# Row-split output and logit products, and the transposed keys taken out of PSUM by ScalarE in two of three frames

**Profile.** The page is one execution under the profiler, slowest core; times in us unless marked ns, Lnnn a source line. Parts: engine busy times, 40 slices in busy tenths (PEclk is TensorE's granted clock), DMA queues, the critical chain, the costliest instruction groups (busy, mean ns, idle before and its releaser), DMA issues.

```text
span 562.4 us, 9126 instructions
## 1 busy us (share of the span) xinstructions
PE 488.3 (87%) x3296; PEld 444.3 (79%) x3296; DVE 373.5 (66%) x640; ACT 270.6 (48%) x435; POOL 42.8 (8%) x48
## 2 busy tenths in 40 slices
PE   0429997998999405999999999999999999999995
PEld 0228876887999404999999999798998998988985
DVE  2588799579633513777777777777775787568751
ACT  5998757463222503666666666333334333243312
POOL 2000000000000387000000000000002000020002
PEclk9959999799999655999999999999999999999999
DMA  8960000000000147766667666333233333330001
GB/s 325 421 264 2 1 1 1 2 1 0 2 2 2 36 157 258 259 198 193 188 186 218 212 194 207 93 112 112 85 106 119 103 95 113 84 113 0 1 1 58
DMA packets 22175, 63.64 MB, mean 113 GB/s; under 512 B 2928, under 2 KB 4464, under 8 KB 22128
## 3 DMA queue, kind: packets, MB, share of 16 engines
q1 hardware_dynamic: 20592, 58.27, 32.4%
q0 software_dynamic: 1536, 4.74, 2.2%
HBM read 58.27 MB, written 4.74 MB: 112 GB/s over the span
## 4 chain that ended last, share of the span: by engine, by line
PE 76%; DVE 8%; DMA 5%; issue 4%; POOL 3%; SPq 2%; ACT 1%; DVEq 0%; POOLq 0%; ACTq 0%
PE banks L1134 15%; PE banks L1132 15%; PE banks L1133 15%; PE banks L1142 7%; DMA vv<-v_rows 4%; PE banks L1143 3%; PE banks L983 3%; PE banks L1003 3%; PE banks L1002 3%; POOL rows_by_slot L369 3%; PE banks L971 2%; PE banks L974 2%; PE banks L935 2%; PE banks L1036 1%; PE banks L1013 1%
## 5 line engine op out<-in xcount | busy, mean ns | idle before, releaser
L855 DVE TENSOR_TENSOR w_lo<-raw_early,w_hi 128x768 fp32r<-128x768 f32 x84 | 79.9, 956 | 30.7 <-ACT w_hi L530 29.7
L575 ACT ACTIVATE g_hi<-g_all 128x512 fp32r<-128x512 f32 x48 | 30.3, 632 | 118.4 <-DVE g_all L908 118.4
L530 ACT ACTIVATE w_hi<-raw_early 128x768 fp32r<-128x768 f32 x84 | 70.3, 843 | 33.3 <-PE banks L1143 32.8
L1132 PE MATMUL banks<-w_hi,g_hi 128*128 128x384 f32 x192 | 65.1, 339 | 0.5 <-DVE g_lo L910 0.5
L1134 PE MATMUL banks<-w_hi,g_lo 128*128 128x384 f32 x192 | 65.0, 339 | 0.0
L1133 PE MATMUL banks<-w_lo,g_hi 128*128 128x384 f32 x192 | 64.9, 338 | 0.0
L1142 PE MATMUL banks<-h_hi_lo,w_hi 128*128 128x448 f32 x192 | 63.9, 378 | 1.1 <-DVE h_hi_lo L871 1.0
L910 DVE TENSOR_TENSOR g_lo<-g_all,g_hi 128x512 fp32r<-128x512 f32 x48 | 33.2, 692 | 44.2 <-ACT g_hi L575 44.2
L1132 PE MATMUL banks<-ys_hi,w_hi 128*128 128x512 f32 x144 | 56.1, 390 | 1.2 <-DVE ys_lo L885 1.2
L1134 PE MATMUL banks<-ys_hi,w_lo 128*128 128x512 f32 x144 | 57.1, 397 | 0.0
L1133 PE MATMUL banks<-ys_lo,w_hi 128*128 128x512 f32 x144 | 56.8, 394 | 0.0
(11 more groups left out here) (170 smaller groups left out, 1019.2 us busy)
## 6 DMA issues: line engine op xcount, KB each, us to landing
raw_early<-weights SPq DMA_DIRECT2D x84, 384.0 KB, 3.7
raw_late<-weights SPq DMA_DIRECT2D x28, 384.0 KB, 3.1
xq<-q_rows SPq DMA_DIRECT2D x3, 776.0 KB, 16.7
xq<-rows_by_slot SPq DMA_DIRECT2D x12, 194.0 KB, 4.4
kk<-k_rows SPq DMA_DIRECT2D x3, 768.0 KB, 18.0
vv<-v_rows SPq DMA_DIRECT2D x3, 768.0 KB, 19.3
aa<-a_re_rows SPq DMA_DIRECT2D x2, 768.0 KB, 10.7
th<-a_im_rows SPq DMA_DIRECT2D x2, 768.0 KB, 12.1
```

The source lines that it names most:

```text
L530: A(wh[:, slot, :], raw[slot], ACT.Copy).then_inc(w_hi, 1)
L575: A(gh[:, c % GBUF, :], gg[:, c % GBUF, :], ACT.Copy).then_inc(g_hi, 1)
L855: TT(wl[:, slot, :], raw[slot], wh[:, slot, :].bitcast(F32), ALU.subtract).then_inc(w_lo, 1)
L1132: MM(o, lhsT=whi, rhs=mhi, start=first, stop=False)
```

**Timings so far.**

| what | before |
|---|---|
| time, median of 3 (lowest to highest) | 563.51 us (563.39 to 563.84) |
| profiled execution: its time, its span | 564.38 us, 562.4 us |
| PE, PEld busy over the span | 488.3 us (87%), 444.3 us (79%) |
| DVE, ACT busy over the span | 373.5 us (66%), 270.6 us (48%) |
| kT out of PSUM by DVE (L692), 45 to 175 us | 21 times, mean 687 ns |
| qT out of PSUM by ACT (L464), 45 to 175 us | 21 times, mean 591 ns |
| output products L1002, L1003, whole span | 192 records each, 271 and 279 ns |
| logits L1036, 45 to 175 us | 48 records, mean 243 ns |

**Reference program.**

```python
for t in range(S):
    ar, ai = (a_re_n[:, :, t, :, None], a_im_n[:, :, t, :, None])
    new_re = ar * S_re - ai * S_im
    new_im = ar * S_im + ai * S_re
    kv = np.einsum('bhd,bhe->bhde', k[:, :, t], v[:, :, t])
    S_re, S_im = (new_re + kv, new_im)
    y[:, :, t] = np.einsum('bhd,bhde->bhe', q[:, :, t], S_re)
...
logits = x @ w_gate                       # 1536 x 384 by 384 x 8
expert_idx = np.argmax(logits, axis=1)
...                                       # experts of capacity 384, relu, then the gate weight
h = x @ w_in
g = np.maximum(h, 0.0) + alpha * np.minimum(h, 0.0)
return (g @ w_out).astype(np.float32)
```

**Change tried.** Each output product and each logit product becomes two, one for the rows 0 to 63 of its result and one for the rows 64 to 127: the stationary operand is 64 columns instead of 128, and the moving operand is streamed for each half. In the second and third frame the copy of the transposed keys out of PSUM moves from VectorE to ScalarE, where it stands right behind the copy of the queries.

```diff
+        ROW_HALVES = (slice(0, P // 2), slice(P // 2, P))
...
+            def k_evacuate(f, g):
+                act.wait_ge(scored, KT_FREE + 8 * f + (g + 1 - 2))
+                A(kT[:, g % 2, :], TRK[0:DP, :], ACT.Copy).then_inc(k_out, 1)
...
                 if f < NF and step >= 2:
                     q_evacuate(f, s)
+                    if f >= 1:
+                        k_evacuate(f, s)
...
             def k_evacuate(f, g):
+                if f >= 1:
+                    return
                 dve.wait_ge(transposed, 8 * f + (g + 1))
...
                 for i in range(G4):
                     h = g % 2 * G4 + i
-                    o = YB[:, h * D:(h + 1) * D]
-                    MM(o, lhsT=sc[:, g % 2, i * P:(i + 1) * P], rhs=v(i), start=True, stop=False)
-                    x = MM(o, lhsT=qT[:, g % 4, i * P:(i + 1) * P], rhs=w[:, b * UW + h * D:b * UW + (h + 1) * D],
-                           start=False, stop=True)
+                    for r in ROW_HALVES:
+                        MM(YB[r, h * D:(h + 1) * D], lhsT=sc[:, g % 2, i * P + r.start:i * P + r.stop], rhs=v(i),
+                           start=True, stop=False)
+                    for r in ROW_HALVES:
+                        x = MM(YB[r, h * D:(h + 1) * D], lhsT=qT[:, g % 4, i * P + r.start:i * P + r.stop],
+                               rhs=w[:, b * UW + h * D:b * UW + (h + 1) * D], start=False, stop=True)
...
                 for k in range(KB):
-                    x = MM(LB[:, o:o + E], lhsT=xT[:, t % 2, k * P:(k + 1) * P], rhs=wgate[:, k, :],
-                           start=(k == 0), stop=(k == KB - 1))
+                    for r in ROW_HALVES:
+                        x = MM(LB[r, o:o + E], lhsT=xT[:, t % 2, k * P + r.start:k * P + r.stop], rhs=wgate[:, k, :],
+                               start=(k == 0), stop=(k == KB - 1))
```

**Effect.** Run time went down by 2.3%.

| | before | after |
|---|---|---|
| time, median | 563.45 us (562.80 to 563.84, 4 runs) | 550.45 us (550.15 to 551.39, 4 runs) |
| span of the profiled execution | 562.4 us | 548.3 us |

The ratio is 0.9773 (95% interval 0.9756 to 0.9790): 13.0 us faster. The forecast was 553.5 us in a range of 549.0 to 558.5, a gain of 10.

The account below looks back on a forecast made before the run. TensorE was taken to bound the third frame and about half of each of the first two, with VectorE and ScalarE on the chain between frames. Terms 4 + 4.5 + 2 + 1.5 - 2 = 10 us gave 553.5 us, between 549.0 and 558.5.

Parts of the forecast that it names:

- The third frame's products: Output products of all eight groups of the third frame, where TensorE is always busy: 0.5 us saved per group, 4 us.
- the logits: A tile's logits as twelve halves at 37 ns take 0.44 us instead of 0.59; twelve tiles give about 2 us.
- the first frame: Output products of some five first-frame groups on the chain, 0.5 us each; with four of the second, 4.5 us.
- the second frame's products: Output products of some four second-frame groups, 0.5 us saved each; with five of the first, 4.5 us.
- the key copies: VectorE loses 16 copies, 1.5 to 2 us won; later ScalarE copies before TensorE, output's included, cost 2 us.
- The price of a half product: Output half records priced like the state update's, 37 ns each, 1.18 to 1.35 us a group; 0.5 us saved taken.
- The strongest way to slower: Halves accumulating into one region do not overlap, each near 111 ns: 30 us more, or 590 us; slower had 0.05.

**Why the prediction came out right, with terms that were not.**

**The direction and the cause were right.** The cause is the split of the output products. With it alone the kernel took 551.67 us, against 563.58 us for the kernel before beside it; with the key copies alone it took 564.77 us, no difference from before. It pays where TensorE has no gaps: with only the third frame's output products split the kernel was 6.1 us faster, with only the first frame's it was not faster at all (ratio 0.9994, 0.9974 to 1.0015).

**That the sum came close is partly luck.** The forecast was a gain of 10 us and the gain was 13, but the terms missed both ways. The third frame's products gave 5.5 us for a forecast of 4, the logits 0.6 for 2, the first frame nothing for 2.5, the second frame's products about 2.8 for 2, the key copies about 1 us where the forecast had a small loss on balance (1.5 won, 2 lost), and about 1.7 us of the profiled difference is a shorter stretch at half clock, which was no term at all.

**The price of a half product was too high.** The forecast priced the split products by the state update, which already had this form, at 37 ns a half record, and rounded down to 0.5 us saved per group. The records came out at 29 ns, a group at 0.97 us instead of 1.89 us in the same place, and a group with its update at 1.53 us instead of 2.48 (2.40 us in the other such groups). The third frame, all changes together, got 6.1 us shorter (37.21 to 31.12 us) where 4 us for products and about 2 us for logits had been forecast; of this the products are 5.5 us (37.21 to 31.73 us with nothing else split), the logits 0.6 us. Four of its eight groups have no state update behind them and saved less, 0.65 us each (1.72 to 1.07 us).

**Why halves are cheap: they run beside each other.** With the same half products issued eight for the upper rows and then eight for the lower, a half record cost 58 ns instead of 29 and the kernel took 560.8 us instead of 550.45. A full record before cost 111 ns (two start every 0.222 us). So a half costs half of a whole if its neighbour is of the same half, which saves nothing (1.80 us for a group without a state update, 1.72 us before), and a quarter if it is of the other (1.07 us). The strongest way to slower, that halves accumulating into one region would not overlap, did not happen: they alternate between two regions at 29 ns. This is what the Trainium skill says in "TensorEngine Tiling (Array Packing)", section Key Properties: different tiles can load weights and multiply in parallel. These runs agree, 29 ns against 58 ns.

**The first frame's part was wrong.** About 2.5 us were forecast from five groups of the first frame, which were taken to be on the chain. They gave nothing. The profile before does show TensorE busy 12.00 of 12 us from 45 to 57 us, but its sums for the next decay started there 0.17 us behind the end of the product of VectorE that they need (49.84 + 1.74 = 51.58 us). VectorE was as close to being the pace as TensorE. Before:

```profile
49.84 1.74 DVE L637 TENSOR_TENSOR lr<-lr,t 128x1536 f32<-128x1536 f32 x1
...
51.75 0.90 PE L942 MATMUL banks<-lr,ones 128*112 128x384 f32 x2
```

In the kernel after TensorE waits 1.25 us at the same place,

```profile
50.48 1.75 DVE L644 TENSOR_TENSOR lr<-lr,t 128x1536 f32<-128x1536 f32 x1
...
52.28 0.90 PE L951 MATMUL banks<-lr,ones 128*112 128x384 f32 x2 [1.25 <-DVE lr L644]
```

and starts these sums at 52.28 us. It came to the wait in front of the second frame 1.2 us earlier (92.17 us, 93.40 before) and left it 0.26 us earlier (96.18, 96.44 before), as that wait ends with ScalarE's own chain (logarithms, then the copies of queries, keys and output).

**The second frame gave more than forecast, partly by the clock.** It got 6.7 us shorter where some 2 us for products and 1.5 to 2 us for the key copies had been forecast. In both profiles TensorE's granted clock fell to half (1.2 GHz) behind the long wait between the frames (3.04 us before, 4.01 us after). Before, it stayed at half for some 6.7 us of dense work (97.5 to about 104.2 us); after, for some 3.3 us (96.3 to about 99.6 us):

```profile
94.00:105.00 11.00, 8.82 (x119) 7.57 (x120) 6.06 (x8) 9.55 (x13) 0.00 (x0) 0.84 0.01 3
```

The missing share of clock over 94 to 105 us is 0.31 x 11 = 3.4 us before and 0.16 x 11 = 1.8 us after: about 1.7 us of the 6.7 by the profiled executions. This part is not shown to come from the change. The kernel with only the third frame's products split, the same as before up to there, also had 0.84, and its second frame took 50.00 us. With no stretch at half clock in the second frame, that frame took 48.41 us with its products whole and 45.63 us with them split, so the split is worth 2.8 us there. The rest, about 2 us, goes with the key copies, which lengthen the wait ahead of it by 1.0 us; it is a difference of single executions and no more than an estimate.

**The key copies: both sides near what was forecast, and they cancel alone.** The wait for ScalarE grew by 1.0 us (3.04 to 4.01), as forecast; with products and logits split and the copies left on VectorE it stayed at 3.04 us. With nothing but the copies moved, the first frame ended 0.7 to 1.3 us later and the second was about 1.1 us shorter beyond the clock's share; the kernel was the same within its interval.

**The logits gave 0.6 us, not 2.** A tile's products take 0.14 us less (0.59 to 0.45), which would be 1.7 us for twelve tiles. The neighbours give it back. With output products split and logits whole, the scores between two tiles' logits took 0.97 us:

```profile
149.77 1.14 PE L984 MATMUL banks<-qT,kT 112*128 112x128 f32 x8
150.74 0.73 PE L1039 MATMUL banks<-wgate,xT 128*128 128x8 f32 x6
```

With the logits split as well they took 150.82 - 149.73 = 1.09 us. The transposes ahead of the logits took 0.97 us instead of 0.87, and those behind 0.48 instead of 0.45. Two tiles save 0.28 us and give back 0.25. The Trainium skill, "TensorEngine Tiling (Array Packing)", section Key Properties, says that a change of the tiling mode drains TensorE. The 0.12 us more for the scores between half-width products fit that sentence; no run here takes the drain apart from other costs.

**What to carry to other kernels.**

A float32 product whose result fills 128 rows but has few moving columns (48 here; no run tried another width at this place) is worth splitting into two halves of 64 rows if the halves alternate; with the halves in a row the split is worth next to nothing. Judge it by the stretches where TensorE has nothing to wait for: busy 100% in a stretch was not enough in the first frame, where a wait for VectorE stood right behind it. Few halves between full-width products (the logits) bring little, since the full-width work beside them took 0.03 to 0.12 us more at each place. And look at the granted clock in the profiles before a difference between two executions is given to a change.

**What the hardware showed that was not expected.**

The stretch at half clock moves. In the profile of the kernel before it lies at the start of the second frame; in the one with output products only it had come some 13 us earlier, into work paced by VectorE, and cost nothing visible there: the first frame ended at 94.75 us, earlier than in any other kernel. It did so too in the profile with only the first frame's products split, and that execution was 3.3 us below its kernel's median.

Before:

```profile
97.50:100.00 2.50, 2.50 (x26) 2.32 (x24) 0.64 (x1) 1.72 (x3) 0.00 (x0) 0.52 0.00 0
100.00:102.00 2.00, 2.00 (x11) 2.00 (x11) 0.03 (x1) 0.03 (x1) 0.00 (x0) 0.50 0.00 0
```

Output products only:

```profile
84.00:92.00 8.00, 7.39 (x82) 6.72 (x83) 5.31 (x10) 5.12 (x5) 0.00 (x0) 0.57 0.00 0
92.00:95.00 3.00, 2.20 (x18) 1.82 (x16) 2.97 (x7) 3.00 (x4) 0.00 (x0) 1.00 0.00 0
```

The same kernel can differ by 4 us with its mean granted clock (551.3 us at 0.952 and 555.5 us at 0.945 with output products and logits split). A faster TensorE waits more where others set the pace: with keys on VectorE and products whole its waits in front of the third frame were 0.70, 0.50 and 0.25 us, with products split 1.48, 1.29 and 0.93 us, and with the keys on ScalarE as well 0.86, 0.87 and 0.38 us. Whether more waiting makes the clock fall more often is not shown: two executions with the same waits of 1.48, 1.29 and 0.9 us went both ways, one with a fall of the clock (output products and logits split) and one without (output products only).
